# Dense products in halves between pairs of transposes, the inverse root in two parts, and one placement pass in the routing

## The diff under test

The words of a unit are put in another order; up and down can be issued as two halves (up0, up1, down0, down1); the inverse root is cut into its Sqrt (root1) and its Ln and Exp (root2); `near` gets two buffers; each token's bias is made in the dense tail; the wait for the stored rows moves from the end of the dense block to GpSimd's first gather; the placement of token numbers and gates is one pass with 64 columns instead of two with 32; the plan of tiles is computed after the placement's operands; the wait for x in an expert tile comes after the register loads.

```diff
-PE_PREP = "tot r0 r1 r2 r3 pre q0 q1 q2 q3 k0 k1 k2 k3 tot1"
-PE_SLOT = ("1 w0 up w1 down 2 w2 up w3 down 3 w4 up r0 r1 down 4 w5 up pre r2 r3 down 5 w6 up 6 w7 "
-           "q0 q1 down 7 q2 q3 k0 k1 w8 up k2 k3 keys0 keys1 keys2 keys3 down cross0 cross1 state0 state1 tot out0 out1")
-ACT_PREP = ("squares root offset tot double squares r0 r1 r2 r3 root pre q0 q1 q2 q3 k0 k1 k2 k3 p1 offset "
+PE_PREP = "tot pre r0 r1 r2 r3 q0 q1 q2 q3 k0 k1 k2 k3 tot1"
+PE_SLOT = ("1 w0 up w1 down 2 w2 up w3 down 3 w4 up down 4 w5 up pre r0 r1 down 5 w6 up r2 r3 6 w7 down0 q0 q1 down1 q2 q3 7 "
+           "k0 k1 w8 up0 k2 k3 up1 keys0 keys1 down0 keys2 keys3 down1 cross0 cross1 state0 state1 tot out0 out1")
+ACT_PREP = ("squares root1 root2 offset tot double squares root1 root2 pre r0 r1 r2 r3 q0 q1 q2 q3 k0 k1 k2 k3 p1 offset "
             "tot1")
-ACT_SLOT = ("w0 p2 w1 soft x1 w2 p3 squares w3 soft double w4 p4 soft r0 r1 x3 w5 pre p5 r2 r3 soft "
-            "root w6 b6 spread soft w7 q0 q1 b7 q2 q3 k0 k1 offset w8 k2 k3 x5 p1 keys0 keys1 keys2 keys3 soft "
-            "cross0 cross1 tot y0 y1")
+ACT_SLOT = ("w0 p2 w1 soft x1 w2 p3 w3 soft squares w4 p4 double soft x3 root1 w5 p5 pre r0 r1 soft root2 w6 r2 r3 soft b6 w7 "
+            "q0 q1 q2 q3 b7 k0 k1 spread x5 w8 k2 k3 keys0 keys1 keys2 keys3 p1 soft offset cross0 cross1 tot y0 y1")
-DVE_SLOT = ("1 P1 m1 soft n2 2 P2 m2 soft n3 3 P3 m3 soft n0 4 P4 m4 soft apply "
-            "5 P5 m5 soft featq featk 6 m6 7 m7 soft n1 c1 c2 c3 c4 c5 diag state0 state1")
+DVE_SLOT = ("1 P1 m1 soft n2 2 P2 m2 soft n3 3 P3 m3 soft n0 4 P4 m4 soft apply 5 P5 m5 soft featq featk 6 m6 n1 7 m7 soft "
+            "c1 c2 c3 c4 c5 state0 state1 diag")
...
-        near = sb("near", [P, 2, 2, NR])
+        near = [sb(f"near{i}", [P, 2, 2, NR]) for i in range(2)]
...
-                sp.wait_ge(x2_out, 16 * NT + 16)
...
+            def inverse_of_root(b, u):
+
+                g = b * UB + u
                 act.wait_ge(inv_step, g * 3 + 1)
                 act.activation(root[:, :], root[:, :], ACT.Ln).then_inc(inv_step, 1)
...
-            def down(n, j, par, m):
-
-                pe.wait_ge(g_ready, n + 1 + FREE)
-                if j == 0:
-                    wait(pe, x2_ready, m * 2 + FREE)
-                for f2 in range(2):
+            def down(n, j, par, m, halves=(0, 1)):
+
+                if 0 in halves:
+                    pe.wait_ge(g_ready, n + 1 + FREE)
+                    if j == 0:
+                        wait(pe, x2_ready, m * 2 + FREE)
+                for f2 in halves:
                     for t in range(2):
...
-                mm.then_inc(g_used, 1)
+                if 1 in halves:
+                    mm.then_inc(g_used, 1)
...
-                    wait(dve, spreaded, g)
+                    wait(dve, spreaded, g - 1)
...
+            def bias_of_tokens():
...
+                nc.vector.tensor_add(token_bias[:, :], token_bias[:, :], other).then_inc(bias_step, 1)
...
             def tail():
                 for n in range((B - 1) * PB * FG + FG - LAG, B * PB * FG + 1):
                     softplus(n - 1, (n - 1) % 2)
+                    if n == (B - 1) * PB * FG + FG:
+                        bias_of_tokens()
...
-        worth = sb("worth", [P, 2, NT, 32])
+        worth = sb("worth", [P, NT, 2, 32])
...
             pool.wait_ge(cleared, 2)
+            pool.wait_ge(x2_out, 16 * NT + 16)
...
-            for part in range(2):
-                pe.wait_ge(worth_ready, part + 1)
-                for n in range(NT):
-                    if part == 0 and n % ROWS_AT == 0:
-                        pe.wait_ge(rows_ready, n // ROWS_AT + 1)
-                    mm = pe.matmul(po[part][:, 0:32], at_row[:, n, :], worth[:, part, n, :], start=(n == 0),
-                                   stop=(n == NT - 1))
-                mm.then_inc(placed, 1)
+            pe.wait_ge(worth_ready, 2)
+            for n in range(NT):
+                if n % ROWS_AT == 0:
+                    pe.wait_ge(rows_ready, n // ROWS_AT + 1)
+                mm = pe.matmul(po[0][:, 0:64], at_row[:, n, :], worth[:, n, :, :].rearrange("p o s -> p (o s)"),
+                               start=(n == 0), stop=(n == NT - 1))
+            mm.then_inc(placed, 1)
             pe.wait_ge(plan_ready, 1)
...
-                if x == 0:
-                    pe.wait_ge(x_taken, i + 1)
                 place = pe.value_load(which_i[0:1, bass.ds(i, 1)], min_val=0, max_val=RING - 1)
                 if x == 0:
                     need = pe.value_load(loads_i[0:1, bass.ds(i, 1)], min_val=1, max_val=NE)
                     pe.wait_ge(loaded, need)
+                    pe.wait_ge(x_taken, i + 1)
...
-            link(nc.vector.tensor_scalar(isone[:, :], ids[:, :, 0:1].rearrange("p n o -> p (n o)"), 1.0, None, ALU.is_equal))
...
-            link(nc.vector.tensor_add(logits[:, :], logits[:, :], t1[:, :]))
+            link(nc.vector.tensor_add(logits[:, :], logits[:, :], token_bias[:, :]))
```

More of the change, by code:

```diff
@@ L201, in attention_and_dense @@
 def attention_and_dense(nc, q, k, v, a_re, a_im, w_in, w_out, w_gate, modality_id, bias, x2_dram, logits, ident, ids,
-                        bias_sb):
+                        bias_sb, token_bias, x2_sb, x2_out):
     with ExitStack() as ctx:
@@ L257, in attention_and_dense @@
         gT = sb("gT", [P, 2, 2 * TP])
-        x2_sb = sb("x2_sb", [P, 2, DM])
         pt = [ps(f"pt{i}", [P, 512]) for i in range(2)]
@@ L269, in attention_and_dense @@
         small_in = sem("small_in")
+        bias_step = sem("bias_step")
         a_in = sem("a_in")
@@ L317, in attention_and_dense @@
         x2_ready = sem("x2_ready")
-        x2_out = sem("x2_out")
         sp_passed = sem("sp_passed")
@@ L681, in spread @@
                         attn[mine, :, :, :].rearrange("p h q (c x) -> p (h q c) x", c=NC)[:, :, blk * BLK:(blk + 1) * BLK],
-                        near[mine, :, :, :].rearrange("p h q (c x) -> p (h q c) x", c=NC), ACT.Copy)
+                        near[u % 2][mine, :, :, :].rearrange("p h q (c x) -> p (h q c) x", c=NC), ACT.Copy)
                 copy.then_inc(spreaded, 1)
@@ L768, in stages @@
                             squares_of(*third)
-                    elif word == "root":
+                    elif word == "root1":
                         if third:
                             inverse_root(*third)
+                    elif word == "root2":
+                        if third:
+                            inverse_of_root(*third)
                     elif word == "offset":
@@ L808, in _ @@
             inverse_root(0, 0)
+            inverse_of_root(0, 0)
             inverse_offset(0, 0)
-            for i, word in enumerate(pre[3:], 3):
+            for i, word in enumerate(pre[4:], 4):
                 if word in ("tot", "tot1"):
@@ L960, in down, with up @@
                                        stop=(j == FG - 1 and f2 == 1))
-                mm.then_inc(g_used, 1)
[L963 to L971, removed]
+                if 1 in halves:
+                    mm.then_inc(g_used, 1)
+            def up(n, j, par, p, arrived, halves=(0, 1)):
+                if 0 in halves:
+                    if arrived is not None:
+                        pe.wait_ge(weights_in, 48)
+                        pe.wait_ge(y_in, arrived)
+                    wait(pe, g_ready, n - 1 + FREE)
+                    if isinstance(n, int) and n == 1:
+                        pe.wait_ge(wt_ready, 1)
+                for f2 in halves:
                     for kk in range(KD):
@@ L975, in up @@
                                        xT[:, kk, p * TP:(p + 1) * TP], start=(kk == 0), stop=(kk == KD - 1))
-                mm.then_inc(h_done, 1)
+                if 1 in halves:
+                    mm.then_inc(h_done, 1)
             def compose(f):
@@ L996, in stages @@
                 for word in words:
-                    if word == "up":
+                    halves = (int(word[-1]),) if word[:-1] in ("up", "down") else (0, 1)
+                    if word[:2] == "up":
                         n = group(b, u, n_up)
@@ L1003, in stages @@
                                 arrived = (b * UB + (0 if k < PB else 2)) * 80
-                            up(n, j, (n_up + LAG) % 2, k % PB, arrived)
-                        n_up += 1
-                    elif word == "down":
+                            up(n, j, (n_up + LAG) % 2, k % PB, arrived, halves)
+                        n_up += 1 in halves
+                    elif word[:4] == "down":
                         n = group(b, u, n_down)
@@ L1009, in stages @@
                             at = FG + GU * u + n_down - LAG - 2
-                            down(n - 2, at % FG, (n_down + LAG) % 2, (b - 1) * PB + at // FG)
-                        n_down += 1
+                            down(n - 2, at % FG, (n_down + LAG) % 2, (b - 1) * PB + at // FG, halves)
+                        n_down += 1 in halves
                     elif word[0] == "w":
@@ L1134, in prep @@
```

(61 more changed lines are left out.)

## The computation

```python
# 1. attention as a gated linear recurrence: B, H, S, D = 4, 8, 768, 48
mag = sqrt(a_re**2 + a_im**2)
scale = minimum(mag, 0.999) / (mag + 1e-6)
for t in range(S):                      # complex state S_re, S_im: [B, H, D, D]
    S = (a[t] * scale[t])[:, None] * S + outer(k[t], v[t])
    y[t] = q[t] @ S_re
# 2. dense part: 3072 tokens, 384 -> 2048 -> 384, softplus between
x2 = softplus(y @ w_in) @ w_out
# 3. eight experts, one for each token, 384 -> 1024 -> 384
logits = x2 @ w_gate + modality_bias[modality_id]
e = argmax(logits); gate = softmax(logits)[e]
out = gate * (maximum(x2 @ w1[e], 0) @ w2[e])
```

## The kernel as it stood

| | |
|---|---|
| median of 3 runs | 1486.47 us (1483.46 to 1487.24) |
| profiled execution, its own time | 1488.83 us |
| its span in the trace | 1487.1 us |
| PE, DVE, ACT, POOL busy | 85%, 58%, 45%, 28% |

### Its profile

One profiled execution on the slowest core, in us unless ns is written; L12 is line 12 of the kernel. 1 busy time (PEld: TensorE's weight loads), 2 busy tenths in 40 slices (PEclk: granted clock), 3 DMA queues, 4 the chain that ended last, 5 costly groups with the idle time before them and its releaser, 6 DMA issues. The chain is left out here.

```text
span 1487.1 us, 29219 instructions
## 1 busy us (share of the span) xinstructions
PE 1257.7 (85%) x10413; PEld 877.2 (59%) x10414; DVE 867.3 (58%) x1513; ACT 662.7 (45%) x1233; POOL 415.8 (28%) x483
## 2 busy tenths in 40 slices
PE   1247879889889888898898898999769999999997
PEld 0136756656667566566676666777555555555554
DVE  6877887887787777877877875511231222222221
ACT  4364575685775755756757755533200110011000
POOL 2236326336246143262461440000001111111111
PEclk9855568999999999999999999999959999999999
DMA  3602202202203021121131110000158231010000
GB/s 90 208 17 65 49 17 65 49 29 65 56 21 76 18 61 33 36 73 43 34 76 34 33 44 1 21 19 11 63 208 297 100 110 37 25 35 25 24 16 4
DMA packets 124747, 85.09 MB, mean 57 GB/s; under 512 B 86056, under 2 KB 118902, under 8 KB 124240
## 3 DMA queue, kind: packets, MB, share of 16 engines
q1 hardware_dynamic: 120656, 74.00, 17.6%
q0 software_dynamic: 3968, 9.45, 2.0%
HBM read 70.63 MB, written 10.81 MB: 55 GB/s over the span
## 5 line engine op out<-in xcount | busy, mean ns | idle before, releaser
L973 PE MATMUL ph<-xT,w_in_sb 128*128 128x256 f32 x1152 | 287.2, 401 | 0.2 <-DVE gT L1202 0.2
L958 PE MATMUL acc<-w_out_sb,gT 128*128 128x392 f32 x768 | 271.3, 497 | 0.0
L1153 DVE TENSOR_TENSOR feat<-feat,decay 96x1536 f32<-96x1536 f32 x112 | 208.0, 1857 | 107.4 <-PE sc L885 83.7
L973 PEld LDWEIGHTS ph<-xT,w_in_sb 128*128 128x128 f32 x1152 | 224.8, 201 | 37.4 <-issue 0.8
L389 POOL TENSOR_TENSOR scan<-total 128x252 f32<-128x252 f32 (+2 forms) x90 | 89.0, 989 | 529.5 <-ACT total L631 519.6
L1460 ACT ACTIVATE hid<-p 128x512 f32<-128x512 f32 x62 | 37.0, 597 | 354.9 <-PE pht L1512 251.1
L958 PEld LDWEIGHTS acc<-w_out_sb,gT 128*128 128x128 f32 x768 | 143.2, 192 | 84.2 <-issue 2.1
L1502 PE MATMUL p<-ring,xgT 128*128 x372 | 173.6, 604 | 4.6 <-issue 4.6
L1523 PE MATMUL po<-ring,hidT 128*128 x496 | 165.2, 486 | 0.7 <-DVE hidT L1649 0.7
L1523 PEld LDWEIGHTS po<-ring,hidT 128*128 128x128 f32 x496 | 91.9, 190 | 58.9 <-issue 1.4
L390 POOL TENSOR_TENSOR scan<-total 128x252 f32<-128x252 f32 (+2 forms) x90 | 117.2, 1303 | 0.0
(11 more groups left out here) (188 smaller groups left out, 1968.4 us busy)
## 6 DMA issues: line engine op xcount, KB each, us to landing
ring<-in_moe_w SPq DMA_DIRECT2D x16, 1536.0 KB, 12.3
ra<-in_a_re SPq DMA_DIRECT2D x32, 144.0 KB, 2.9
ra<-in_a_im SPq DMA_DIRECT2D x32, 144.0 KB, 3.0
rq<-in_q SPq DMA_DIRECT2D x32, 144.0 KB, 2.9
rk<-in_k SPq DMA_DIRECT2D x32, 144.0 KB, 3.0
rows<-in_q SPq DMA_DIRECT2D x64, 72.0 KB
rows<-in_k SPq DMA_DIRECT2D x64, 72.0 KB
vt<-in_v SPq DMA_DIRECT2D x64, 72.0 KB, 2.3
```

Of the source, the lines that this page charges most:

```text
L958: mm = pe.matmul(acc[t][:, 0:DM + NE], gT[:, par, f2 * TP + t * P:f2 * TP + (t + 1) * P], w_out_sb[:, 2 * j + f2, :], start=(j == 0 and f2 ...
L973: mm = pe.matmul(ph[par][:, f2 * TP:(f2 + 1) * TP], w_in_sb[:, kk, (2 * j + f2) * P:(2 * j + f2 + 1) * P], xT[:, kk, p * TP:(p + 1) * TP], ...
L1153: nc.vector.tensor_mul(both, both, factor).then_inc(updated, 1)
```

## Timing with the edit

Run time went down by 3.8%.

| | before | after |
|---|---|---|
| median | 1485.53 us (4 runs) | 1429.77 us (4 runs, 1425.81 to 1431.36) |
| ratio to before, 95% interval | | 0.9621 (0.9597 to 0.9646) |
| profiled execution, its own time | 1488.83 us | 1431.36 us |
| span in the trace | 1487.1 us | 1429.6 us |

The kernel became 55.8 us faster, 3.8%. The traces divide the 57.5 us between the spans at two instants, the issue of the last store of the dense part and the first expert product. The store came 44.4 us earlier (1068.73 us before, 1024.30 after), from there to the first expert product it took 34.3 us instead of 44.7, and the rest was 2.6 us shorter.

The account below looks back on a forecast made before the run. TensorE's queue order was taken to bound the attention stages, and a serial chain the stretch from dense part to experts. From 1486 us, 45 us for attention and 10 us for routing come off: 1431 us, range 1402 to 1466.

Parts of the forecast that it names:

- The units: Attention units: 60 us gained from shorter waits and less slow products, 15 us given back at pre, net 45 us.
- 60 us of gain: Attention, 15 units: about 2.5 of 4.9 us of waits go in each, and 1.5 us of the slow product.
- Waits ahead of the q, k and keys transposes: Last stage of a unit: transposes wait for ScalarE to empty banks; about 2.5 of 4.9 us a unit would go.
- the cut of the inverse root: ScalarE's queue: the inverse root leaves the place ahead of the q turns, part of the 2.5 us a unit.
- Slower matmuls behind the holes: Dense product behind the holes: 5.05 us where its like took 2.86, at lower clock; 1.5 us a unit would go.
- The transposes of GpSimd's totals (pre) wait longer: TensorE: r0 r1 turns (about 1.6 us) leave from ahead of pre, which waits 1 us longer; 15 us back.
- The routing: Serial chain between dense part and experts, with register loads of the first two tiles: about 10 us gained.
- from the last store to the first routing operation: End of the dense stage: the chain loses the wait for the stored rows, about 2 us.
- the bias: Serial chain between dense part and experts: it loses the bias, 1.4 us.
- the plan less the added multiply: Routing chain: it loses the plan, 2 us, and gains one 0.96 us multiply.
- from the one-hot rows to the first expert product: One placement of about 10 us replaces two in 20.66; 4 us won. Register loads ahead, first two tiles: 2 us.
- The other side: Units wait 1.2 us longer each from VectorE's 3.8 us norm work and GpSimd's scan: 1494 us; chance of slower 0.05.

## Afterwards

### Why the time came out as predicted, and which of its terms did not

The prediction gave 1431 us and the kernel took 1429.77 us (0.9621 of before, 0.9597 to 0.9646). The main cause of the gain: in the last stage of an attention unit TensorE's transposes stood waiting, most of the time for ScalarE to empty the PSUM bank they write, the rest for VectorE's rows of q. The new order takes ScalarE work out of the way of the copies that empty the banks, puts a dense product ahead of the first q transposes, and lays halves of dense products between the others. Ahead of the q, k and keys transposes TensorE waited 61.3 us in twelve units before and 15.0 us after; the twelve units became 36.4 us shorter (700.6 to 664.2 us), and all sixteen with the dense tail 44.4 us.

**The units, forecast 45 us, measured 44.4 us: the sum held, its terms did not.** The prediction had 60 us of gain and 15 us given back. That the sum came within 1 us is luck: waits shrank by 2.2 us a unit more than was forecast (0.8 of it ahead of the r transposes), and two waits on the other side, one of them not in the sum, took 2.2 us more back.

- *Waits ahead of the q, k and keys transposes: forecast 2.5 us a unit, measured 3.9.* Too low; it expected half of 4.9 us a unit to go. The reading of these waits was partly wrong too. It took all of them for waits on ScalarE, while 13.2 of the 61.3 us were waits for VectorE's `fq`. Those were gone as soon as half a dense product stood ahead of the first q transposes. The new order was worth more than the halves: with all dense products whole and everything else changed the kernel took 1438.29 us, only about 7 us more than the changed one. That kernel has the new order on every engine, TensorE's included. Halves alone, in the old order, gave about 20 us beyond the new routing. The two gains don't add, since either covers some of the same holes.
- *What in the order did it.* The prediction named the cut of the inverse root, and that step failed. Putting the root back uncut at about its old place cost only 5 us, because ScalarE had idle time there (32.4 us ahead of its r copies in twelve units, of which 3.9 us were left). Putting ScalarE's copies of `near` into `attn` (the spread, 2.1 us) back ahead of the q copies cost 19 us: they had no idle time to fill. The same root work placed one step later, directly ahead of the q copies, cost about 73 us; TensorE then stood still for 5.72 us in the unit looked at. So the spread, which the prediction left out, carried more than the cut that it named. With the spread back, twelve units took 22.3 us more: the waits on the `feat` copies rose by 14.7 us, the matmuls took 11.6 us longer, and the wait for GpSimd's totals was 7.3 us shorter. The spread, the cut and the halves, taken back one by one, account for about 31 of the 44 us. What the rest is due to stays open. One candidate is the dense product ahead of the first q transposes, which no run takes away from the new order.
- *Slower matmuls behind the holes: forecast 1.5 us a unit, measured 1.4.* Right in size. The same 6677 matmul records took 588.8 us instead of 605.4. The place was only partly right: the `up` products took 10.1 us less and the k transposes 7.2 us less, but the `down` products took 9.5 us more. About 4 us of that came with the halving alone (188.6 against 184.6 us in the old order). The rest goes with the new hole ahead of the totals' transposes: in the unit looked at, the whole `down` behind it took 3.27 us instead of 2.80, and with that hole all but gone, by r0 r1 put back ahead of it, all `down` products took 189.6 us instead of 194.2.
- *The transposes of GpSimd's totals (pre) wait longer: forecast 1 us a unit, measured 1.8.* Right mechanism, too small. TensorE reached them sooner for two reasons, the r0 r1 transposes out of its way and the unit before being shorter, while the scan became no shorter (GpSimd busy 284.45 us in twelve units, 275.95 before). The 1.6 us that the prediction gave r0 r1 were 0.86 us of work and 0.71 us of wait ahead of it in the unit looked at. With r0 r1 put back ahead of pre that wait fell from 26.3 to 1.5 us and the kernel took 1423.27 us, about 7 us less than as changed. This part of the change costs time.
- *The transposes of the next totals (tot) wait for ScalarE's `crossed` copies: not forecast, 1.4 us a unit.* ScalarE now does `soft` and `offset` (3.2 us) directly ahead of `crossed`; before, only `soft` (1.9 us) stood there, and `offset` ahead of the k2 k3 copies. That this order makes the wait was read from ScalarE's timeline and not tried alone:

```profile
662.24 0.57 ACT L722 ACTIVATE ebuf<-ph 128x512 f32<-128x512 f32 x1
...
664.04 0.67 ACT L608 ACTIVATE inv<-clamped 128x576 f32<-128x576 f32 x1
664.74 0.68 ACT L610 ACTIVATE inv<-inv 128x576 f32<-128x576 f32 x1
665.33 0.85 ACT L578 ACTIVATE crossed<-pt 128x384 f32<-128x384 f32 x2
```

**The routing, forecast 10 us, measured 13.1 us in the trace and 11.9 us when changed alone** (1475.07 us, 0.9885 to 0.9939 of before). The two timelines give each term, with the forecast in brackets: from the last store to the first routing operation 1.5 us (2), the bias 1.35 us (1.4), the plan less the added multiply 1.2 us (1.0), from the one-hot rows to the first expert product 6.4 us, in which the first tile's register loads are 1.4 us (4 and 1), and 2.6 us in what follows (1 for the second tile's register loads). So the terms too small were the last two. The placement became 10.2 us shorter, and about 5 us of that were won, since TensorE now waits 4.98 us for the gathered rows where it used to do the second placement. In the second tile the wait ahead of the products fell from 2.24 to 0.87 us, and the six products behind it took 2.84 us instead of 4.14.

**The other side, a slower kernel at 1494 us,** rested on VectorE's norm work ahead of level 7 and GpSimd as the bound of a unit. GpSimd did take back more than forecast. The norm work did not matter: levels 6 and 7 waited 1.0 us for VectorE in twelve units, 3.6 before, and its roots were ready. With the root directly ahead of the q copies, that norm part waited 3.90 us for it:

```profile
709.45 0.76 DVE L340 TENSOR_TENSOR work<-work,clamped 128x576 f32<-128x576 f32 x1 [3.90 <-ACT work L602]
```

### What to carry to other kernels

When the bottleneck engine waits in small holes for copies of another engine, read first what that engine does between its last deadline and these copies: 2.1 us a unit of spread copies cost 19 us over the kernel there, while the cut that took 3.3 us a unit of root work out of a place with idle time gave 5. Look at each wait by what it was for: some of them here were for an input from VectorE, and a product placed ahead covered them. Splitting a long product to fill the holes was worth about 20 us in the old order, and 7 us where the copies' queue had been cleared and the products moved. An input that a slow engine delivers just in time (the totals from GpSimd) needs work ahead of it that doesn't depend on it. Moving such work behind it raised the wait from 4.4 to 26.3 us in twelve units.

### What the runs showed of the hardware

The cost of a hole is more than the hole. The same matmuls of twelve units (6677 records, 6678 in the last) took 588.80 us where the units lasted 664.2 us, 600.37 us where they lasted 686.5 (the spread ahead of the q copies), and 612.95 us where they lasted 734.6 (the root ahead of the q copies), at mean granted clocks of 0.94, 0.92 and 0.89. So of the 70.4 us between the first and the last, 24.2 us were in slower matmuls and the rest in idle time. In the last, a 5.72 us wait was followed by a stretch at 0.62, between the chip's two levels of 1.2 and 2.4 GHz.

```profile
175.60:910.20 734.60, 612.95 (x6678) 466.61 (x6676) 569.75 (x920) 460.13 (x854) 284.26 (x312) 0.89 0.18 44
```

GpSimd's same 312 operations took 284.45 us after and 275.95 before. The Trainium skill, "GPSIMD Engine Reference", section "Key points", says that GpSimd shares its SBUF interfaces with VectorE, with contention where VectorE's instructions read two inputs from SBUF; that fits the rise, but no run here isolates it.
